# Widths of an expert pass in steps of two columns, shorter transposes, and the weight remainders all on VectorE, in a float32 attention, routing and two-layer kernel

**Trace summary.** The page is one execution under the profiler, slowest core; times in us unless marked ns, Lnnn a source line. Parts: engine busy times, 40 slices in busy tenths (PEclk is TensorE's granted clock), DMA queues, the critical chain, the costliest instruction groups (busy, mean ns, idle before and its releaser), DMA issues.

```text
span 528.7 us, 9304 instructions
## 1 busy us (share of the span) xinstructions
PE 506.7 (96%) x3352; PEld 442.8 (84%) x3352; DVE 309.0 (58%) x583; ACT 240.7 (46%) x431; POOL 133.3 (25%) x170
## 2 busy tenths in 40 slices
PE   5999869999999999999999999999999999999995
PEld 4788659889999999999888888888888888888884
DVE  3887897567776777867645344363443445534431
ACT  1334514567566675666733343343433434334220
POOL 3787762032240532514470000030000003000002
PEclk9999987999999999999999999999999999999998
DMA  8999432854747647556356332233322235200002
GB/s 263 369 296 374 165 125 89 340 193 154 269 170 255 214 162 277 195 196 238 90 104 130 118 121 80 81 139 124 135 79 81 79 94 225 81 0 2 0 1 79
DMA packets 15917, 81.75 MB, mean 155 GB/s; under 512 B 3365, under 2 KB 3749, under 8 KB 7440
## 3 DMA queue, kind: packets, MB, share of 16 engines
q1 hardware_dynamic: 12240, 75.02, 41.3%
q0 software_dynamic: 2832, 6.22, 3.2%
q10 hardware_dynamic: 816, 0.12, 0.2%
HBM read 76.72 MB, written 6.30 MB: 157 GB/s over the span
## 4 chain that ended last, share of the span: by engine, by line
PE 87%; DVE 5%; DMA 3%; issue 2%; POOL 1%; ACT 1%; POOLq 0%; SPq 0%; DVEq 0%; ACTq 0%
PE up_ps L1167 13%; PE up_ps L1169 13%; PE up_ps L1168 13%; PE acc_ps L1174 9%; PE acc_ps L1168 8%; PE acc_ps L1167 8%; PE acc_ps L1169 8%; PE acc_ps L1175 5%; PE y_ps L1014 2%; DMA rows<-token_rows,pick 2%; PE tp_ps L1159 1%; PE sc_ps L1000 1%; PE y_ps L1039 1%; DMA out_sb<-decay 1%; DMA tile_in<-qkv 1%
## 5 line engine op out<-in xcount | busy, mean ns | idle before, releaser
L780 DVE TENSOR_TENSOR w_lo<-stage,w_hi 128x1024 fp32r<-128x1024 f32 x109 | 137.3, 1265 | 0.1
L584 ACT CAST w_hi<-stage 128x1024 fp32r<-128x1024 f32 x112 | 115.9, 1043 | 1.8 <-DMA stage<-experts 1.8
L976 DVE TENSOR_TENSOR act_out<-up_ps,act_out 128x512 f32<-128x512 f32 x48 | 33.2, 692 | 138.6 <-ACT act_out L658 138.6
L658 ACT ACTIVATE act_out<-up_ps 128x512 f32<-128x512 f32 x48 | 28.8, 600 | 154.7 <-PE up_ps L1169 154.7
L1174 PE MATMUL acc_ps<-h_two,w_hi 128*128 128x432 f32 x256 | 82.5, 374 | 0.0
L1167 PE MATMUL up_ps<-x_two,w_lo 128*128 128x216 f32 x256 | 71.7, 280 | 5.2 <-DVE x_two L910 4.1
L1167 PE MATMUL up_ps<-mid_hi,w_lo 128*128 128x512 f32 x192 | 75.8, 395 | 0.3 <-DVE h_two L981 0.3
L1168 PE MATMUL up_ps<-mid_lo,w_hi 128*128 128x512 f32 x192 | 75.7, 394 | 0.0
L1169 PE MATMUL up_ps<-mid_hi,w_hi 128*128 128x512 f32 x192 | 75.7, 394 | 0.0
L1168 PE MATMUL acc_ps<-w_lo,h_two 128*128 128x512 f32 x192 | 75.2, 392 | 0.0
L1167 PE MATMUL acc_ps<-w_hi,h_two 128*128 128x512 f32 x192 | 74.9, 390 | 0.0
(11 more groups left out here) (153 smaller groups left out, 771.4 us busy)
## 6 DMA issues: line engine op xcount, KB each, us to landing
stage<-experts SPq DMA_DIRECT2D x32, 1024.0 KB, 5.0
stage<-dense SPq DMA_DIRECT2D x24, 1024.0 KB, 4.8
tile_in<-qkv SPq DMA_DIRECT2D x7, 1024.0 KB, 8.6
stage<-qkv SPq DMA_DIRECT2D x3, 1024.0 KB, 8.6
token_rows<-x_wt SPq DMA_DIRECT2D x12, 256.0 KB, 8.3
tile_in<-qkv SPq DMA_DIRECT2D x4, 512.0 KB, 5.0
rows<-token_rows,pick POOLq DMA_INDIRECT x18, 5.4
out_sb<-decay SPq DMA_DIRECT2D x1, 256.0 KB, 4.6
```

The costliest lines, as they stand in the source:

```text
L584: nc.scalar.copy(w_hi[:, ring, :, :], src).then_inc(hi_done, 1)
L658: nc.scalar.activation(act_out[:, g % 2, :], up_ps[:, g % 2, :], ACT.Sigmoid).then_inc(sig_done, 1)
L780: nc.vector.tensor_tensor(w_lo[:, ring, :, :], src, w_hi[:, ring, :, :].bitcast(F32), ALU.subtract).then_inc(lo_done, 1)
L976: nc.vector.tensor_tensor(act_out[:, g % 2, :], up_ps[:, g % 2, :], act_out[:, g % 2, :], ALU.mult).then_inc(silu_done, 1)
```

**Starting point.**

| | before |
|---|---|
| time, median of 3 | 529.74 us (529.52 to 530.95) |
| profiled execution: its own time | 530.99 us |
| span of the profile | 528.7 us |
| TensorE matmul (PE) busy | 506.7 us, 96% |
| VectorE (DVE) busy | 309.0 us, 58% |
| ScalarE (ACT) busy | 240.7 us, 46% |
| GpSimd (POOL) busy | 133.3 us, 25% |

**Task.**

```python
# attention with decay: B=2, H=8, S=768, D=64
for t in range(S):
    state = gamma * state + outer(k[:, :, t], v[:, :, t])
    y[:, :, t] = scale * q[:, :, t] @ state
x = y.transpose(0, 2, 1, 3).reshape(1536, 512)

# one of 8 experts for each token, capacity 384
logits = x @ w_gate
expert = argmax(logits);  gate = max(softmax(logits))
x_out[i] = gate[i] * (relu(x[i] @ w1[expert[i]]) @ w2[expert[i]])   # 512 -> 1024 -> 512, zero beyond capacity

# dense layer
h = x_out @ w_in                      # 512 -> 2048
out = (h * sigmoid(h)) @ w_out        # 2048 -> 512
```

**Modification.**

- The list of widths has sixteen entries with the full one, two columns apart from 204 to 220; the order of the branches starts with 212, then 214. With a largest group of 213 tokens the width becomes 214, the second branch.
- In the second half of the rows of a pass, TensorE turns 96 rows (at this width) and not 128.
- GpSimd no longer computes the weight remainders of slots 2 and 3; VectorE does so, that of slot 3 inside pass 0. The remainder of slot 1 is computed in two halves.
- VectorE: the running sums move from ahead of pass 0 into it, and are made with fewer operations. The table of passes is filled after step 1 of pass 0, not after step 0. The counts are formed before the marks of the last tile. Choosing the expert of tile 10 comes after scaling tile 11.
- ScalarE clears the unused columns, which VectorE did, and its order at the end of the routing is another.
- TensorE's order at the end of the routing is another: transposes and placing matmuls are spread between the gate's products.
- GpSimd makes the decay tables one tile later.

```diff
--- before.py
+++ after.py
@@ -37,8 +37,8 @@
 STEPS1 = FE // PART
 STEPS2 = F2 // PART
 WIDE = 256
-NARROW = (176, 192, 200, 208, 216, 224, 240)
-WIDTH_ORDER = (4, 3, 5, 2, 6, 1, 7, 0)
+NARROW = (176, 192, 200, 204, 206, 208, 210, 212, 214, 216, 218, 220, 224, 232, 240)
+WIDTH_ORDER = (7, 8, 6, 5, 9, 4, 10, 3, 11, 12, 2, 13, 1, 14, 15, 0)
 BLOCK = 512
 BLOCKS = TOKENS // BLOCK
 PASSES = 16
...
 LOADS = 4
 MARKS = 3
-POOL_LO = 2
 LATE = 9
...
                 if t == TILES - 1:
                     mark_places(t - 3)
                 decay_values(t)
-                if t < 3:
-                    for c0 in ((1, 2), (3,), (4, 5))[t]:
+                if 1 <= t <= 3:
+                    for c0 in ((1, 2), (3, 4), (5,))[t - 1]:
                         decay_table(c0)
-                elif t < TILES - 1:
+                if 3 <= t < TILES - 1:
                     mark_places(t - 3)
             last_row = pool.to_reg(TOKENS - 1)
             last_early = pool.to_reg(PART * LATE - 1)
...
             for t in range(LATE, TILES - 1):
                 mark_places(t)
-            for slot in range(POOL_LO, AHEAD):
-                src, ring, u = piece(slot)
-                pool.wait_ge(hi_done, slot + 1)
-                pool.wait_ge(lo_done, slot)
-                nc.gpsimd.tensor_tensor(w_lo[:, ring, :, :], src, w_hi[:, ring, :, :].bitcast(F32), ALU.subtract
-                                        ).then_inc(lo_done, 1)
             for i in range(4):
                 pool.wait_ge(rows_out[i], 16 * len(range(i, TILES, 4)))
             pool.wait_ge(class_done, 1)
...
                     copy_state(t)
-                if t >= 1:
+                if 1 <= t < TILES - 1:
                     softmax_sum(t - 1)
-                if t >= LATE:
-                    for slot in ((0,), (1, 2), (3,))[t - LATE]:
-                        split_hi(slot, 16)
+                if t >= TILES - AHEAD:
+                    split_hi(t - TILES + AHEAD, 16)
+            weigh_rows(TILES - 3)
+            softmax_sum(TILES - 2)
             copy_lT(TILES - 1)
-            weigh_rows(TILES - 3)
+            weigh_rows(TILES - 2)
             softmax_sum(TILES - 1)
-            weigh_rows(TILES - 2)
             weigh_rows(TILES - 1)
             act.wait_ge(class_done, 1)
...
                 nc.scalar.copy(x_two[:, 2 * i:2 * i + 2, 0, :],
                                tp_ps[:, i, :].rearrange("p (c n) -> p c n", c=2)).then_inc(xT_hi_done, 1)
+            def clear_tails(bank):
+
+                for half in range(2):
+                    tail = bank[:, :, WIDE * half + NARROW[0]:WIDE * (half + 1)]
+                    last = nc.scalar.copy(tail, zeros[:].unsqueeze(1).to_broadcast(list(tail.shape)))
+                return last
+
+            clear_tails(up_ps).then_inc(tails_cleared, 1)
             copy_xT(0, 0)
             copy_xT(0, 1)
+            act.wait_ge(id_table_done, 1)
+            clear_tails(acc_ps).then_inc(acc_read, 4)
             with act.Fori(0, n_pass) as p:
                 for f in range(STEPS1):
...
@@ -780,11 +783,12 @@
                 nc.vector.tensor_tensor(w_lo[:, ring, :, :], src, w_hi[:, ring, :, :].bitcast(F32), ALU.subtract
                                         ).then_inc(lo_done, 1)
-            def split_first(half):
-
-                dve.wait_ge(hi_done, 1)
-                last = nc.vector.tensor_tensor(w_lo[:, 0, half, :], stage[:, 0, 0, half, :],
-                                               w_hi[:, 0, half, :].bitcast(F32), ALU.subtract)
+            def split_half(slot, half):
+
+                src, ring, u = piece(slot)
+                dve.wait_ge(hi_done, slot + 1)
+                last = nc.vector.tensor_tensor(w_lo[:, ring, half, :], src[:, half, :],
+                                               w_hi[:, ring, half, :].bitcast(F32), ALU.subtract)
                 if half == 1:
                     last.then_inc(lo_done, 1)
...
                 mask_scores(t)
                 if t == 0:
                     prepare()
-                if 2 <= t < TILES - 1:
+                if t >= 2:
                     place_rows(t - 2)
-                if t >= 1:
+                if 1 <= t < TILES - 1:
                     choose_expert(t - 1)
-                if t >= TILES - 2:
-                    split_first(t - TILES + 2)
+                if TILES - 3 <= t < TILES - 1:
+                    split_half(0, t - TILES + 3)
+            mark_rows(TILES - 3)
             scale_x(TILES - 1)
-            place_rows(TILES - 3)
+            choose_expert(TILES - 2)
             read_ranks(TILES - 2)
-            mark_rows(TILES - 3)
-            choose_expert(TILES - 1)
             place_rows(TILES - 2)
             mark_rows(TILES - 2)
+            choose_expert(TILES - 1)
+            split_half(1, 0)
             read_ranks(TILES - 1)
             place_rows(TILES - 1)
             mark_rows(TILES - 1)
-            mark_last()
             n_e = counts[:]
...
                                          ct[:, C_WIDTH:C_WIDTH + len(NARROW)], ALU.is_gt))
             with nc.allow_low_precision("small whole numbers"):
                 nc.vector.reduce_sum(passes[:, 0:1], over[:], AX.XY)
                 nc.vector.reduce_sum(passes[:, 2:3], above[:], AX.X).then_inc(class_done, 1)
-
-            offset = pre[:, 3, ZP - 1:ZP + EXPERTS - 1]
-            ends = prs[:, 3, ZP:]
-            starts = prs[:, 3, ZP - 1:ZP + EXPERTS - 1]
-            shape = [PART, PASSES, EXPERTS]
-            pass_no = ct[:, C_PASS:C_PASS + PASSES]
-
-            def sum_up():
-
...
-                            link(last)
-                    link(last)
...
+            mark_last()
+
+            ends = run[:, 3, ZP:]
+
+            def add_up(n):
+
+                for i, step in enumerate((1, 2, 4)):
+                    link(nc.vector.tensor_tensor(run[:, i + 1, ZP:], n if i == 0 else run[:, i, ZP:],
+                                                 run[:, i, ZP - step:ZP + EXPERTS - step], ALU.add))
+
+            def place_passes():
+
+                nc.vector.tensor_copy(stack[:, 0, :], n_e)
+                nc.vector.reduce_sum(stack[:, 1, :], over[:], AX.X)
+                link(nc.vector.reduce_sum(run[:, 0, ZP:], over[:], AX.X))
+                add_up(stack[:, 1, :])
+                pass_no = ct[:, C_PASS:C_PASS + PASSES]
+                shape = [PART, PASSES, EXPERTS]
+                nc.vector.tensor_scalar(passes[:, 1:2], run[:, 3, ZP + EXPERTS - 1:], -1.0, None, ALU.add)
                 link(nc.vector.tensor_tensor(past[:], pass_no.unsqueeze(2).to_broadcast(shape),
                                              ends.unsqueeze(1).to_broadcast(shape), ALU.is_ge))
-                link(nc.vector.reduce_sum(d0[:], past[:], AX.X))
-                link(nc.vector.tensor_scalar(pass_e[:], d0[:], float(EXPERTS - 1), None, ALU.min))
-                link(nc.vector.tensor_tensor(pass_oh[:], pass_e[:].unsqueeze(2).to_broadcast(shape),
-                                             ct[:, C_IOTA:C_IOTA + EXPERTS].unsqueeze(1).to_broadcast(shape),
...
-
+                nc.vector.reduce_sum(pass_e[:], past[:], AX.X)
                 for i in range(2):
-                    last = nc.vector.tensor_tensor(picks[:, i, :, :], pass_oh[:],
+                    last = nc.vector.tensor_tensor(picks[:, i, :, :], past[:],
                                                    stack[:, i, :].unsqueeze(1).to_broadcast(shape), ALU.mult)
                 link(last)
+                nc.vector.tensor_scalar(e_row[:], pass_e[:], float(EXPERTS - 1), float(TILES), ALU.min, ALU.mult)
+                nc.vector.tensor_scalar(table[:, :, 0], pass_e[:], float(EXPERTS - 1), None, ALU.min)
                 link(nc.vector.reduce_sum(vals[:], picks[:], AX.X))
-                nc.vector.tensor_scalar(e_row[:], pass_e[:], float(TILES), None, ALU.mult)
-                nc.vector.tensor_copy(table[:, :, 0], pass_e[:])
                 link(nc.vector.tensor_tensor(d0[:], pass_no, vals[:, 1, :], ALU.subtract))
                 nc.vector.scalar_tensor_tensor(table[:, :, 1], d0[:], float(WIDE // PART), e_row[:], ALU.mult, ALU.add)
                 nc.vector.scalar_tensor_tensor(table[:, :, 2], d0[:], float(WIDE), vals[:, 0, :], ALU.mult, ALU.add
                                                ).then_inc(table_done, 1)
-            def place_passes():
-
-                find_passes()
-                fill_table()
-
             def sort_places():
-                tshape = [PART, TILES, EXPERTS]
-                link(nc.vector.tensor_tensor(ohoff[:], onehot[:], offset.unsqueeze(1).to_broadcast(tshape), ALU.mult))
+                link(nc.vector.tensor_copy(run[:, 0, ZP:], n_e))
+                add_up(n_e)
+                shape = [PART, TILES, EXPERTS]
+                link(nc.vector.tensor_tensor(ohoff[:], onehot[:],
+                                             run[:, 3, ZP - 1:ZP + EXPERTS - 1].unsqueeze(1).to_broadcast(shape), ALU.mult))
```

(69 more changed lines are left out.)

**After the run.** Run time stayed within half a per cent, up by 0.37%.

| | before | after |
|---|---|---|
| time, median of 20 runs each | 530.25 us (529.40 to 531.73) | 531.91 us (528.11 to 535.48) |
| ratio after to before | | 1.0037, 95% interval 1.0021 to 1.0052 |
| span of the profile | 528.7 us | 529.8 us |
| TensorE matmul busy | 506.7 us | 505.9 us |
| ScalarE waiting for weights | 1.8 us | 8.1 us |

What follows compares the result with a forecast made beforehand. TensorE was taken to bound the expert passes, with the table and pass 1's rows a second bound in pass 0. Table 2.5, clock -1, width 1.3, transposes 1.3, orders 0.5: 4.6 us, to 525.1 us (521.5 to 529.3).

Steps and rivals of the forecast that it cites:

- The slow additions: Ahead of pass 0: VectorE's additions of 2.30 and 2.19 us beside GpSimd's remainders vanish; pass 0 starts at 74 to 76 us.
- The table: Table of passes, in pass 0: about 4.4 and 2 us less, nearly 4 us more work ahead; ready 2.5 us earlier.
- Little of the early start comes through: Start of pass 0: its gain is cut to what the table gains; the rest becomes some 4 us of waiting.
- The second bound: In pass 0: table ready at 85.7 us, second half of pass 1's rows lands 12.5 us later, where TensorE waits 0.65 us.
- The clock: At the transposes in pass 0: the new wait may bring back half speed, costing 3 us; 1 us counted against the change.
- The opposing case of the forecast: Table delayed 1.5 us, 3 us of half clock, narrower matmuls return only 2.6 us: 531.6 us; slower given 0.07.
- The width: Expert matmuls: two columns of 216 fewer, 0.93% of about 165 us less a fixed cost per matmul, saves 1.3 us.
- The transposes: Expert passes: four transposes take 0.66 us; a quarter off in eight passes saves 1.3 us.
- The attention: Ahead of the expert passes: the new orders and the decay tables may give 0.5 us.

**Why the prediction was wrong.**

The forecast was 525.1 us and a faster kernel; the kernel takes 531.9 us and is 0.4% slower than before (530.25 us).

**The main cause.** Two small parts of the change cost more than the rest brings. First, the table of passes moved from step 0 of pass 0 to step 1, while the rows and weights of pass 1 can only be fetched behind the table. With the table put back after step 0, and nothing else changed, the kernel takes 528.4 us, 3.6 us less. Second, the width in use became the second branch of the chain instead of the first. With 214 put first it takes 530.2 us, 1.8 us less. With both, 526.4 us: 5.5 us less than the changed kernel and 0.86% (0.5 to 1.2%) faster than the kernel before. In the traces the loss lies in pass 0: it took 25.9 us before, 29.8 us after and 25.6 us with both parts put back. The rest of the change is worth 3.9 us. That this is near the 4.6 us of the forecast is chance: the parts that the forecast priced came out otherwise, as follows.

**The slow additions.** Said: two additions of 8 elements take 2.30 and 2.19 us beside GpSimd, which computes two weight remainders, and moving those removes this. Right: the additions take 0.17 to 0.19 us after, and pass 0 starts 2.5 us earlier. The Trainium skill, "GPSIMD Engine Reference", section "1. Specifications", lists GpSimd's interfaces to SBUF, the on-chip memory of the operands, as shared with VectorE, with contention when a VectorE instruction has two inputs in SBUF. The trace agrees, 2.30 us beside GpSimd's subtraction against 0.17 us without it.

**The table, the step that failed.** Said: ahead of the table VectorE loses 4.4 us of slow additions and some 2 us of clears and routing, and gains nearly 4 us of remainders, so the table comes 2.5 us earlier. It came 0.44 us earlier. What failed is the first half of this sum, 6.4 us. VectorE began to split the rows of pass 0 at 74.62 us and not at 78.29, only 3.7 us earlier, because ScalarE's copy of these rows ended at 74.6 us in both kernels: once the additions were gone, the rows themselves were the limit, and an attention that had become 2.2 us longer kept them there. With ScalarE's first weights put back to their old tile the split began at 72.35 us, 5.9 us earlier than before. The second half was priced rightly: from the split to the table took 10.7 us after and 7.4 us before, 3.2 us more. What was not asked is what the place of the table does to pass 0. From the start of pass 0 to the table took 6.7 us before, 8.7 us after, and 6.7 us again with the table after step 0 and 214 first; between step 0 and step 1 lie one more remainder (1.2 us), one more split of the hidden values (0.4 us) and 0.4 us of waiting for ScalarE.

**"Little of the early start comes through".** The second bound (rows of pass 1 land some 12 us behind the table) was read rightly: the second half of them was turned 11.6 to 12.6 us behind the table in the traces of all kernels that do the full work. It was taken as fixed in time, though, and it is not independent of the start: the table hangs on the hidden values of pass 0. With 8.2 us of filler on TensorE ahead of pass 0, which began 8.8 us later, the table came 9.8 us later and the kernel took 10.5 us more. With the table after step 0 and 214 first, pass 0 began 3.5 us earlier than before and the span was 4.2 us shorter. So a shift of the start passes through the table; what must not grow is the distance between them.

**The clock.** Said: the longer wait, some 4 us, may bring back the half clock behind it; 1 us was charged. Both came: 3.6 us of waiting, and a granted clock of 0.50 from 97 to 102 us. But the half clock of before, from 79 to 85 us, lay in pass 0 as well and was gone: TensorE was busy at half clock in pass 0 for 6.0 us before and 5.7 us after, so what made this pass 3.9 us longer is idle time, 4.7 against 1.05 us. The clock shows beside the kernel with both parts put back, where it stayed at 1.00: that pass 0 is 4.2 us shorter than the changed kernel's, with 1.4 us less idle and, by an estimate (half of 5.7 us), 2.9 us less lost to the clock. The executions of the kernel with the table alone put back say the same: the three fastest (525.5 to 526.7 us) had a mean granted clock of 0.997, the four slowest (529.6 to 530.5 us) one of 0.990 to 0.992, and 0.006 of 527 us is 3 us, an estimate. So the 3.6 us that came from putting the table back, where 2 us were expected, are in good part clock. The opposing case of the forecast, 531.6 us, was nearly the time measured, but by luck: it had a table 1.5 us later (it came 0.44 us earlier) and 2.6 us from narrower matmuls (0.6 us came).

**The branch, missed.** Nothing was charged for it. The code of a whole pass stands in each branch. With 214 second, TensorE began pass 0 between 1.3 and 4.1 us behind its split rows, with nothing left to wait for in the trace; with 214 first, 0.7 and 0.9 us. Before, it began 0.05 us behind them, but they came so late that any such delay was hidden. With 214 second, one 16 KB packet of the instruction queue lies 2.9 to 3.4 us ahead of the start and another just behind it, however long the data had been ready; with 214 first, only one lies there. That the gap is the time to fetch code was argued from these packets; what is shown is that the order of the branches causes it.

**The width, mis-sized.** Said: two columns of 216 save 1.3 us. At 176, 214 and 216 columns alike the first layer's matmuls begin 0.11 us apart; only the merged product of two halves (432 columns) got shorter with its columns. There four columns in 256 products are 0.43 us at 2.4 GHz, an estimate and the most that the width can have saved. The Trainium skill, "TensorE: Matmul & The Clock Gate", section "LDWEIGHTS (loading the stationary operand)", gives the load of P columns of weights P/1.2 ns, by which 128 columns are an estimated 107 ns; the width of the product does not enter. The trace agrees, with 111 to 112 ns between products whose own columns would take 73 to 90 ns (176 and 216 at 2.4 GHz). This could have been read from the kernel before: 216 columns at 2.4 GHz are 90 ns.

**The transposes, mis-sized.** Said: 1.3 us. The step that holds them got 0.07 us shorter in each pass (3.43 to 3.36 us between hidden remainders), some 0.5 us in all. Width and transposes together made a pass 0.08 us shorter (21.44 to 21.36 us), 0.6 us in eight passes where 2.6 us were forecast.

**The attention.** A gain of 0.5 us was hoped for; 2.2 us were lost in the traced execution, since ScalarE stands behind a weight load. Taken away alone, this loss left the time where it was (532.1 us); in the one execution that was traced, the start of pass 0 lagged 3.9 us behind its rows. Whether it would gain with the branch and the table mended was not tried.

**What to carry to other kernels.**

When a delay goes, the next one behind it may have been hidden: ask when the inputs themselves arrive. Before counting a gain at the start of a stage, follow the next thing that is fetched from DRAM: what releases it, and whether the change puts work or another engine's step in between. A wait that follows such a gain can cost twice, once as idle time and once in the clock behind it. Keep the branch that is taken first in a chain of branches with long bodies, and take a saving in matmul width only where the distance between starts shows that the columns are what bounds.

**What the runs showed of the hardware.**

- A float32 product of 128x128 by 128 columns, emitted once, ran as two matmuls and took 0.23 us for the pair: 36 of them filled 8.2 us.
- The spacing of the first layer's matmuls at half clock is twice that at full clock whatever the width: 0.213 us at 216 columns before and 0.213 us at 176 columns, though 176 columns at 1.2 GHz are 0.147 us. So what holds them, by the spacing at full clock the load of the weights, takes twice as long at half clock.
- The changed kernel, with the same data, varied by 7 us from run to run (20 runs), by 5 us with the table put back (10 runs) and by 1.2 us with both parts put back (4 runs). Slower executions had a lower mean granted clock: among the 20, the three with 0.995 or more took 528.1 to 529.4 us, the three with 0.986 or less 534.4 to 535.5 us.
- With the code of the pass in the second branch, pass 0 began 2.9 to 3.4 us behind a packet of the instruction queue in six traces, whether its data had been ready for 1.3 us or, with the filler, for 11 us.
